# The last tile's first matrix moved ahead in an expert pipeline, and its hidden rows turned through DRAM

## What was changed

TensorE's program: `up` of the last tile moves ahead of `down` of the third last, and the second last's `down` no longer holds the last tile's transposes. ScalarE: the read back of the second last tile's rows goes ahead of a store, the last tile's rows are written out and read back, and the store of the third last tile's result comes behind that. VectorE: the last tile is transposed from the rows read back; the copy of the third last tile's result moves behind the last tile's ReLU. On both engines the last tile's ReLU keeps its place behind the turned rows of the second last.

```diff
--- before.py
+++ after.py
@@ -1099,12 +1099,14 @@
             rows_turned_out(TILES - 1)
             hid_out(TILES - 2)
             hid_turned_out(TILES - 3, b=1)
+            hid_in(TILES - 2)
             store_rows(TILES - 4)
-            hid_in(TILES - 2)
-            store_rows(TILES - 3)
 
             hid_turned_out(TILES - 2, used=TILES - 2)
             relu_out(TILES - 1)
+            hid_out(TILES - 1)
+            hid_in(TILES - 1)
+            store_rows(TILES - 3)
 
             hid_turned_out(TILES - 1, used=TILES - 1, b=1)
             result_out(TILES - 2)
@@ -1505,10 +1507,11 @@
             turn_hidden(TILES - 3)
             hid_turned_out(TILES - 3, 1)
             result_out(TILES - 4)
-            result_out(TILES - 3, b=1)
             turn_hidden(TILES - 2)
             hid_turned_out(TILES - 2)
             relu_out(TILES - 1, written=True)
+            result_out(TILES - 3, b=1)
+            turn_hidden(TILES - 1)
             hid_turned_out(TILES - 1, 1)
 
 
@@ -1860,9 +1863,9 @@
 
 
             down(TILES - 4)
+            up(TILES - 1, evicted=TILES - 1)
             down(TILES - 3, b=1, evicted=TILES - 4, into=6)
-            up(TILES - 1, evicted=TILES - 1)
-            down(TILES - 2, evicted=TILES - 3, turned=TILES - 1)
+            down(TILES - 2, evicted=TILES - 3)
             down(TILES - 1, b=1, evicted=TILES - 2, into=6)
```

## The program it belongs to

```python
for e in range(E):                       # E = 8, N = 1536 tokens, D = 512, F = 1024
    for k in range(2):
        mask = top2[:, k] == e
        h = np.maximum(x[mask] @ w1[e], 0.0)
        out[mask] += top2_w[mask, k, None] * (h @ w2[e])
```

## The kernel as it stood

| what | value |
|---|---|
| time, median of 3 | 702.19 us (702.04 to 702.5) |
| span of the profiled execution | 701.1 us |
| PE busy | 691.5 us, 99% of the span |
| chain that ended last, share of PE | 93% |
| DVE, ACT, POOL busy | 52%, 31%, 63% |
| granted TensorE clock, all 40 slices | 9 tenths or more |
| one half's ReLU on VectorE (L1345) | 0.69 us |
| the last tile's copy (L1114) | 0.58 us, at 696.24 us |

### Its profile

One profiled execution on the slowest core, in us unless ns is written; L12 is line 12 of the kernel. 1 busy time (PEld: TensorE's weight loads), 2 busy tenths in 40 slices (PEclk: granted clock), 3 DMA queues, 4 the chain that ended last, 5 costly groups with the idle time before them and its releaser, 6 DMA issues.

```text
span 701.1 us, 12308 instructions
## 1 busy us (share of the span) xinstructions
PE 691.5 (99%) x3536; PEld 564.6 (81%) x3537; DVE 361.2 (52%) x821; ACT 217.8 (31%) x511; POOL 444.6 (63%) x280
## 2 busy tenths in 40 slices
PE   8999999999999999999999999999999999999997
PEld 6777788888888888888887888888888888888885
DVE  6888522222343223442265755656555565565654
ACT  7899432223422225222251211122111211121111
POOL 8899879500004000059669989969994999976372
PEclk9999999999999999999999999999999999999999
DMA  7565494000003000053283698596887888867677
GB/s 237 184 210 219 143 324 186 1 0 1 1 0 121 1 0 0 0 207 108 82 324 105 208 310 259 205 314 214 263 277 239 271 273 266 269 191 216 201 246 256
DMA packets 70305, 121.49 MB, mean 173 GB/s; under 512 B 8320, under 2 KB 36096, under 8 KB 69760
## 3 DMA queue, kind: packets, MB, share of 16 engines
q1 hardware_dynamic: 28320, 63.66, 27.3%
q10 hardware_dynamic: 38112, 44.84, 19.1%
q0 software_dynamic: 3840, 12.59, 5.3%
HBM read 81.74 MB, written 39.32 MB: 173 GB/s over the span
## 4 chain that ended last, share of the span: by engine, by line
PE 93%; ACT 4%; DVE 1%; another core or an unknown queue 1%; issue 0%; POOL 0%; ACTq 0%; DVEq 0%; POOLq 0%
PE bank L1813 23%; PE bank L1768 23%; PE bank L1625 19%; PE bank L1677 19%; PE bank L1580 3%; ACT arena L863 3%; PE bank L1542 2%; PE bank L1571 2%; PE bank L1780 1%; PE bank L1699 1%; DVE arena L1133 1%; PE bank L1634 0%; DVE arena L1155 0%; PE bank L1692 0%; PE bank L1750 0%
## 5 line engine op out<-in xcount | busy, mean ns | idle before, releaser
L722 POOL TENSOR_TENSOR ring<-ring_raw,ring 128x2048 fp32r<-128x2048 f32 x32 | 147.7, 4617 | 2.5
L1813 PE MATMUL bank<-ring,hidT_hi 128*128 (+1 forms) x448 | 138.3, 390 | 0.0
L720 POOL TENSOR_TENSOR ring<-ring_raw,ones 128x2048 fp32r<-128x2048 f32 x32 | 115.3, 3605 | 30.3 <-DMA ring_raw<-in_moe_w 30.3
L781 POOL DMA_INDIRECT sorted_x<-y_rows,arena x24 | 23.6, 982 | 169.8 <-DVE arena L1272 163.4
L1768 PE MATMUL bank<-ring,xsT_hi 128*128 x464 | 124.3, 390 | 0.0
L1677 PE MATMUL bank<-gated_hi,w_out_sb 128*128 128x512 f32 x384 | 118.5, 390 | 0.0
L1768 PEld LDWEIGHTS bank<-ring,xsT_hi 128*128 128x128 f32 x464 | 87.0, 188 | 18.2 <-issue 0.3
L1206 DVE TENSOR_TENSOR bank<-bank,arena 128x512 f32<-128x512 f32 x48 | 33.6, 699 | 129.0 <-ACT arena L930 129.0
L1813 PEld LDWEIGHTS bank<-ring,hidT_hi 128*128 128x128 f32 x448 | 83.9, 188 | 17.3
L1813 PE MATMUL bank<-ring,hidT_lo 128*128 (+1 forms) x224 | 87.2, 389 | 0.0
L1677 PEld LDWEIGHTS bank<-gated_hi,w_out_sb 128*128 128x128 f32 x384 | 71.9, 188 | 14.8
(11 more groups left out here) (222 smaller groups left out, 1002.3 us busy)
## 6 DMA issues: line engine op xcount, KB each, us to landing
ring_raw<-in_moe_w SPq DMA_DIRECT2D x48, 512.0 KB, 5.6
hid_by_lane<-hid ACTq DMA_DIRECT2D x28, 512.0 KB, 3.8
hid_lanes<-hid_by_lane ACTq DMA_DIRECT2D x28, 512.0 KB
ring_raw<-in_moe_w SPq DMA_DIRECT2D x8, 1024.0 KB, 7.3
sorted_y<-ys ACTq DMA_DIRECT2D x30, 256.0 KB
xs<-sorted_x ACTq DMA_DIRECT2D x100, 64.0 KB
sorted_y<-zeros SPq DMA_DIRECT2D x1, 4864.0 KB, 25.7
arena<-in_k SPq DMA_DIRECT2D x7, 520.0 KB, 6.6
```

The costliest lines, as they stand in the source:

```text
L720: pool.tensor_tensor(hi, raw, one_like(raw), ALU.mult).then_inc(rounded, 1)
L722: ins = pool.tensor_tensor(lo, raw, hi.bitcast(F32), ALU.subtract)
L781: pool.indirect_dma_start(out=sorted_x[:, :], out_offset=bass.IndirectOffsetOnAxis(ap=row_at[k][:, kk:kk + 1], axis=0), in_=y_rows_all[:, ...
L1813: last = pe.matmul(bank[into][:, :], x[:, c * P:(c + 1) * P], ring[:, bass.ds(at * 2 * WE + (w + CH * FE + c * DM), DM)], start=c == 0 and ...
```

## On the chip

New time over old: 1.0107, so slower.

With the change the kernel took 709.82 us (708.76 to 710.54, four runs) against 702.25 us before (702.04 to 702.5, four runs). The ratio is 1.0107, with a 95% interval of 1.0094 to 1.0119: slower by 7.6 us, and above the upper end of the range given. The profiled execution after was the fastest of its four, 708.76 us with a span of 707.0 us; the span before was 701.1 us. So the two traces account for 5.9 us of the 7.6, and every number read from them is to be taken with that.

A forecast was written before the change was run, and what follows sets the result against it. TensorE was taken to bound the changed stretch. To 702.2 us came a net loss of 3.2 (0.9 gained, about 4 idle) and 0.6 for output stores meeting the last store: 706.0 us, range 704.2 to 709.0.

The forecast's parts named there:

- That TensorE would wait for the last tile's rows: Before TensorE's last block: the rows' trip through DRAM leaves about 4 us of idle TensorE, a net loss of 3.2 us.
- The end behind TensorE: At the kernel's end: the additions' output stores meet the last tile's store, estimated at 0.6 us.
- The clock: TensorE's last block: granted clock falls in the idle stretch, part runs at the lower level, giving 708 to 709.
- The additions: VectorE's eight combining additions, 5.4 us, stood at 688.1; now follow the last hidT_lo at about 695, ending near 700.5.
- The 0.9 us of the transposes: TensorE's chain: eight transposes taken out, 0.88 us, a gain only if the last tile's second matrix finds its rows ready.

The follow-up runs named there:

- run 18: Not a run label: words of "had run 18 extra matmuls", the 128x512 matmuls added between the last two down matrices, into a bank nobody reads.

## Afterwards

### Why the prediction was wrong in size, though not in direction

The kernel became slower by 7.6 us (709.82 for 702.25 us); the forecast was 706.0 us with a range up to 709.0. The main cause of the loss is the last tile's trip through DRAM: with the TensorE transposes replaced by it and nothing else changed, the kernel took 709.31 us against 702.06 before, 7.2 us more. With the new order of matrices and stores alone, and the transposes left on TensorE, it took 705.05 us against 702.27. The losses, 7.2 and 2.8 us, don't add up to the 7.6 of both; by the traces they lie on chains that run beside each other. The trip acts in two places. TensorE waits for the rows and then works at the lower clock for a part of its last matrix. VectorE waits for the same rows, and its nine additions stand behind them, so their output stores start at 694.80 us instead of 688.90. How much of the 7.6 us each place costs alone isn't shown.

- **That TensorE would wait for the last tile's rows: right, with two terms that were off and cancelled.** The forecast had the ReLU done at 682.2, the write landed at 685.8, the read at 690.9 and the last matrix at 694.0 us. The trace has 681.3, 685.9, 690.7 and 693.6. The ReLU came 0.9 us sooner than reckoned, and the write took 4.5 us instead of 3.6, so that 685.8 was met by luck. From the end of the last tile's first matrix (678.5) to the start of its second (693.6) lie 15.1 us: 2.8 until the rows are written out, since the ReLU stands behind the turned rows of the tile before, 4.5 for the write, 4.8 for the read, and 2.9 for transposes, rounding and rest. TensorE had two matrices, 10.9 us, to fill them, and stood idle for the other 4.25. The Trainium skill, "DMA: Bandwidth & Descriptors", section "Anatomy of one DMA — SWDGE (gpsimd) path", gives a fixed part of about 2.0 us and the bytes at 436 GB/s for a transfer on GpSimd's path; an estimate for 512 KB by that is 3.2 us. The transfers here, on ScalarE's queue beside other traffic, took longer, 4.5 and 4.8 us, and 6.6 in a run where output stores went at the same time.
- **The end behind TensorE was mis-sized: this step failed even with all others as forecast.** The forecast allowed 0.6 us for output stores that meet the last tile's store. With the third last tile's store put ahead of the last tile's read, and 18 matmuls whose result nobody reads put into TensorE's wait, the kernel ran as the forecast had drawn it: the last matrix started at 693.87, kept the full clock and ended at 699.6, and the additions ended at 700.55. Yet it took 708.56 us, and its span ended 6.9 us behind TensorE where it had ended 4.9 us behind before: 2.0 us instead of 0.6. All compute engines were done by 700.6, and from 700 to 704 the DMA engines moved 403 GB/s with a busy share of 1.05. They had been full before the change too (398 and 405 GB/s from 693.6 to 697.6), but with stores that had begun 6 us sooner. In the change itself this part grew from 4.9 to 6.0, behind a TensorE that ended later. With five of the additions moved ahead of the last tile's transposes as well, it shrank from 6.9 to 3.2 us, while the last tile's read took longer and TensorE ended 3.3 us later; the time was 707.64 us.
- **The clock stood outside the sum: a term put at nothing.** A fall of TensorE's clock in the idle stretch was named only as a way to a greater loss. It came in all four runs with an idle stretch of 2.35 us or more (2.35, 4.25, 5.37 and 7.22 us). After the 4.25 us here the granted clock went to about 0.5, and the last matrix took 7.34 us instead of 5.61: 1.7 us. The Trainium skill, "TensorE: Matmul & The Clock Gate", section "What's actually happening", has two levels, 1.2 and 2.4 GHz, and the lower after idleness. The trace agrees, with 1.00 up to the end of the wait and 0.51 in a window behind it. With 1.7 us in the sum the forecast would have been 707.7 us. But the clock alone is no lever here: with the 18 added matmuls alone the clock stayed at 1.00, TensorE was done 1.2 us sooner, and the profiled span was 707.0 us all the same (median 708.66, interval overlapping with that of the change).
- **The additions were taken as a block that only needed VectorE: a path that was left out.** The forecast had eight additions follow at about 695 and end by 700.5. There are nine, and seven went in a block from 694.0. The last one began at 701.8, because its rows came late. The third last tile's second matrix now ends 5.0 us later by the traces, and its store stood behind the last tile's read in ScalarE's queue: it was issued at 686.3 instead of 679.7. The last four gathers stood 8.2 us for that store and started at 692.06 instead of 685.04. This move of the store was in the diff and had no term in the sum.
- **These steps overlap.** Without the lower clock and with the store early the time was still 708.56 us, so the clock and the store can't be added to the end's 2.0 us.
- **What the earlier matrix brought.** Against the kernel with the trip alone, TensorE finished 4.3 us sooner by the traces (700.96 for 705.22). Of these 1.4 us lie ahead of the changed stretch: the second last tile's first matrix started at 662.17 here and at 663.52 there, where the granted clock was 0.66 from 10 to 20 us. So the new order brought 2.9 us, and the wait fell from 7.2 to 4.25. Nothing of it arrived, 709.82 us against 709.31: by the traces the part behind TensorE took 6.0 us instead of 3.2.
- **The 0.9 us of the transposes** were saved on TensorE, and became part of its wait.

Left open: the traces differ by 5.9 us and the medians by 7.6. The profiled execution after was 1.1 us faster than its median; the one before had a span of 701.1 us where the runs of 702.0 us had 700.2 to 700.3, and it was 0.5 us behind the trace after already where the changed stretch begins. What the slower executions after spent that time on isn't shown; two of the three had a lower mean clock (0.994 and 0.992 for 0.996), the slowest 0.995. Nor can the medians order the runs with the earlier store (708.44), the kept clock (708.66) and both (708.56), whose intervals overlap; that none of the three is the whole cause is plain, as each stays over 6 us above before. A kernel with the new order in which the gathers don't need the late store wasn't tried.

### What to carry to other kernels

Before work is taken off a busy engine and sent through DRAM, lay the round trip (here 4.5 + 4.8 us, and 2.9 us of other engines behind it) beside the work that is left to hide it, and count the lower clock after the wait as part of its price. At the end of a kernel follow every chain to the output, not that of the busiest engine alone: a tile that is finished later holds its store, the gathers that wait for it, and the output stores. When several such ends lie close together, mending one or two gives little (here at most 1.4 of the 7.6 us by the medians). In a queue that works in order, a store put behind a read that waits is late by that wait.

### What the runs showed of the hardware

- TensorE's clock fell after an idle stretch of 2.35 us too, when the engine had run 18 extra matmuls before it: granted 1.00 up to the restart, 0.69 from 695.5 to 697.5 and 0.50 from 697.5 to 699.5, and the last matrix took 7.35 us. After idle stretches of 0.73 and 0.28 us it stayed at 1.00. The level can fall when the engine is at work again.
- Transfers of one size landed in very different times: the same 512 KB read of the last tile took 4.2, 4.8, 5.5 and 6.6 us in four kernels, the longest when five output stores ran with it; the same 256 KB last store took 4.4 us among output stores and 2.0 to 2.1 us behind them.
